# Values stationary in the expert attention: two experts in two column halves, outputs turned

### Which function is being tuned?

```python
for e in range(E):                       # E = 4, Hd = 64, S = 768, D = 384
    q = x @ wq[e]; k = x @ wk[e]; v = x @ wv[e]
    scores = np.where(causal, -1000000000.0, scale * (q @ k.transpose(0, 2, 1)))
    scores = scores - scores.max(-1, keepdims=True)
    a = np.exp(scores)
    a /= a.sum(-1, keepdims=True) + 1e-09
    ye = a @ v @ wo[e]
    for kk in range(K):                  # K = 2 experts of each token
        mask = topk[:, :, kk] == e
        out += mask[..., None] * w[:, :, kk:kk + 1] * ye
```

### What was edited?

The values become the stationary operand (64 columns) and the turned exponentials the moving one (128 columns). Experts `2a` and `2a + 1`, whose probabilities come from two successive rounds, write to the lower and the upper half of the output's partitions, product by product in turn. So weighted products are issued for two rounds together: those of the first two experts as 8 and 6 products in the third and the fourth round of the pair, those of the other two as 14 products in the first round of the next pair; `pT` gets four buffers. The outputs come out turned, so the coefficients are spread to 64 columns per expert by VectorE, turned by TensorE and copied out by ScalarE. VectorE multiplies the outputs with them, ScalarE copies the high part from the product, and VectorE subtracts it.

```diff
@@ -143,10 +143,10 @@
         xs = sb("xs", [P, NC, DM], on=px)
         px.close()
         pr = sb("pr", [P, 2, S], on=p2)
-        pT = sb("pT", [P, 2, NC + 1, P], on=p2)
+        pT_lower = sb("pT_lower", [P, 2, NC + 1, P], on=p2)
         aT_hi = sb("aT_hi", [P, KT, S], F32R, on=p2)
         aT_lo = sb("aT_lo", [P, KT, S], F32R, on=p2)
-        ysc = sb("ysc", [P, 2, E * HD], on=p2)
+        ysT = sb("ysT", [P, 2, EP, P], on=p2)
         yT_hi = sb("yT_hi", [P, 2, EP, P], F32R, on=p2)
         yT_lo = sb("yT_lo", [P, 2, EP, P], F32R, on=p2)
         ost = sb("ost", [P, 2, DM], on=p2)
...
@@ -171,6 +171,9 @@
         pa.close()
         hT_hi = sb("hT_hi", [P, FT, TF], F32R, on=p2)
         hT_lo = sb("hT_lo", [P, FT, TF], F32R, on=p2)
+        pT_upper = sb("pT_upper", [P, 2, NC + 1, P], on=p2)
+        spread = sb("spread", [P, 2, E * HD], on=p2)
+        coefT = sb("coefT", [P, 2, EP, P], on=p2)
         p2.close()
...
 
             return [(n, *step(n)[:2], kj) for n in (2 * rd, 2 * rd + 1) for kj in range(step(n)[2] + 1)]
 
+        def pT(rd):
+
+            return (pT_lower, pT_upper)[rd // 2 % 2][:, rd % 2, :, :]
+
+        NB = NC + 1
+        HALVES = range(0, (NB + 1) // 2), range((NB + 1) // 2, NB)
+
         def sequences(eng, walk):
 
             with eng.Fori(0, B - 1) as b:
...
 
 
 
-        IN_ROUNDS = 1, 2, (3, 4), (6, 7)
-        IN_FFN = 0, 2, (4, 5), (8, 10)
+        SCALED, TURNED = 1, 2
+        IN_ROUNDS = (3, 4), (6, 7)
+        IN_FFN = (3, 4), (7, 9)
 
         GATE_ROUND = 1
         GS = 11
...
@@ -809,7 +821,7 @@
             def p_out(b, rd):
 
                 act.wait_ge(pt_full, b * ROUNDS + rd + 1)
-                nc.scalar.activation(pT[:, rd % 2, 0:NC + 1:2, :],
+                nc.scalar.activation(pT(rd)[:, 0:NC + 1:2, :],
                                      tp2[:, 0, 0:(NC + 2) // 2 * P].rearrange("p (j q) -> p j q", q=P),
                                      ACT.Copy).then_inc(pt_act, 1)
 
...
                                      sc_ps[:, n % 2, 0:nb, 0:wd], ACT.Exp, bias=nmax[:, n % 2:n % 2 + 1],
                                      accum_out=rowsum[:, slot // 2 % 2, slot % 2, e:e + 1]).then_inc(p_ok, 1)
 
+            def coefs_out(b, m):
+                act.wait_ge(yt_full, b * NPAIR + m + 1)
+                act.wait_ge(ysc_ok, b * NPAIR + m)
+                nc.scalar.activation(coefT[:, :, :, :].rearrange("p s a q -> p (s a q)"), ms_ps[:, :],
+                                     ACT.Copy).then_inc(ct_ok, 1)
+
             def yt_out(b, m):
-                act.wait_ge(yt_full, b * NPAIR + m + 1)
-                nc.scalar.activation(yT_hi[:, :, :, :].rearrange("p s a q -> p (s a q)"), ms_ps[:, :],
+                act.wait_ge(ysc_ok, b * NPAIR + m + 1)
+                nc.scalar.activation(yT_hi[:, :, :, :].rearrange("p s a q -> p (s a q)"),
+                                     ysT[:, :, :, :].rearrange("p s a q -> p (s a q)"),
                                      ACT.Copy).then_inc(yt_hi, 1)
 
             def x2_out(b, slot):
...
@@ -882,6 +899,8 @@
                 for rd in range(ROUNDS):
                     m, i = divmod(2 * rd, PSTEPS)
                     if m:
+                        if i == TURNED:
+                            yt_out(b, m - 1)
                         after_pair(b, m - 1, i, IN_ROUNDS)
                     p_out(b, rd)
                     if rd + 1 < ROUNDS:
@@ -892,8 +911,12 @@
                         nc.scalar.activation(g_exp[:, :, :].rearrange("p t e -> p (t e)"),
                                              g_exp[:, :, :].rearrange("p t e -> p (t e)"),
                                              ACT.Exp).then_inc(gate_exp, 1)
+                    if m and i == 0:
+                        coefs_out(b, m - 1)
                     if m:
                         after_pair(b, m - 1, i + 1, IN_ROUNDS)
+                coefs_out(b, NPAIR - 1)
+                yt_out(b, NPAIR - 1)
                 for n in range(NPAIR * FT):
                     act.wait_ge(f1_full, b * NPAIR * FT + n + 1)
                     nc.scalar.activation(hT_hi[:, n % FT, :], sc_ps[:, n % 4 // 2, n % 2, 0:TF],
...
@@ -1060,13 +1083,14 @@
             def p_out(b, rd):
 
                 dve.wait_ge(pt_full, b * ROUNDS + rd + 1)
-                dve.tensor_copy(pT[:, rd % 2, 1:NC + 1:2, :],
+                dve.tensor_copy(pT(rd)[:, 1:NC + 1:2, :],
                                 tp2[:, 1, 0:(NC + 1) // 2 * P].rearrange("p (j q) -> p j q", q=P)).then_inc(pt_dve, 1)
 
             def coefs(b, m):
 
                 cs = b * (4 * NPAIR) + 4 * m
                 dve.wait_ge(p_ok, b * STEPS + (m + 1) * PSTEPS)
+                dve.wait_ge(yt_full, b * NPAIR + m)
                 if m == 0:
                     dve.wait_ge(gate_ok, b + 1)
                 dve.tensor_scalar(coef[:, :, :], rowsum[:, m % 2, :, :], EPS_SOFT, None,
@@ -1075,23 +1099,23 @@
                 dve.reciprocal(coef[:, :, :], coef[:, :, :]).then_inc(coef_step, 1)
                 dve.wait_ge(coef_step, cs + 2)
                 for j in range(2):
-                    dve.tensor_tensor(coef[:, j, :], coef[:, j, :], gate[:, tile_of(2 * m + j), :],
+                    dve.tensor_tensor(spread[:, j, :].rearrange("p (e d) -> p e d", e=E),
+                                      coef[:, j, :].unsqueeze(2).to_broadcast([P, E, HD]),
+                                      gate[:, tile_of(2 * m + j), :].unsqueeze(2).to_broadcast([P, E, HD]),
                                       ALU.mult).then_inc(coef_step, 1)
 
             def scaled(b, m):
 
-                dve.wait_ge(coef_step, b * (4 * NPAIR) + 4 * m + 4)
+                dve.wait_ge(ct_ok, b * NPAIR + m + 1)
                 dve.wait_ge(y2_full, b * NPAIR + m + 1)
-                if m:
-                    dve.wait_ge(yt_full, b * NPAIR + m)
-                dve.tensor_tensor(ysc[:, :, :].rearrange("p s (e d) -> p (s e) d", e=E),
-                                  yb_ps[:, :].rearrange("p (n d) -> p n d", d=HD),
-                                  coef[:, :, :].rearrange("p s e -> p (s e)").unsqueeze(2)
-                                  .to_broadcast([P, 2 * E, HD]), ALU.mult).then_inc(ysc_ok, 1)
+                dve.wait_ge(yt_lo, b * NPAIR + m)
+                dve.tensor_tensor(ysT[:, :, :, :].rearrange("p s a q -> p (s a q)"), yb_ps[:, :],
+                                  coefT[:, :, :, :].rearrange("p s a q -> p (s a q)"), ALU.mult).then_inc(ysc_ok, 1)
 
             def yt_out(b, m):
                 dve.wait_ge(yt_hi, b * NPAIR + m + 1)
-                dve.tensor_tensor(yT_lo[:, :, :, :].rearrange("p s a q -> p (s a q)"), ms_ps[:, :],
+                dve.tensor_tensor(yT_lo[:, :, :, :].rearrange("p s a q -> p (s a q)"),
+                                  ysT[:, :, :, :].rearrange("p s a q -> p (s a q)"),
                                   yT_hi[:, :, :, :].rearrange("p s a q -> p (s a q)").bitcast(F32),
                                   ALU.subtract).then_inc(yt_lo, 1)
 
...
@@ -1226,8 +1247,14 @@
                         gate_logits(b)
                     if rd == GATE_ROUND + 1:
                         gates(b)
+                    if i + 2 == PSTEPS:
+                        coefs(b, m)
                     if m:
+                        if i + 1 == SCALED:
+                            scaled(b, m - 1)
                         after_pair(b, m - 1, i + 1, IN_ROUNDS)
+                scaled(b, NPAIR - 1)
+                yt_out(b, NPAIR - 1)
                 for m in range(NPAIR):
                     for f in range(FT):
                         n = m * FT + f
@@ -1421,26 +1448,30 @@
                     last = pe.transpose(tp2[:, j % 2, o:o + P], pr[:, n % 2, kj * P:(kj + 1) * P], ident[:, :])
                 last.then_inc(pt_full, 1)
 
-            def weighted(b, rd):
-
-                m, i = divmod(rd, PSTEPS // 2)
-                pe.wait_ge(pt_act, b * ROUNDS + rd + 1)
-                pe.wait_ge(pt_dve, b * ROUNDS + rd + 1)
-                if i == 0:
+            def weighted(b, m, a, part):
+
+                first = 4 * m + 2 * a
+                pe.wait_ge(pt_act, b * ROUNDS + first + 2)
+                pe.wait_ge(pt_dve, b * ROUNDS + first + 2)
+                if a == 0 and part[0] == 0:
                     pe.wait_ge(ysc_ok, b * NPAIR + m)
-                for j, (n, slot, e, kj) in enumerate(blocks(rd)):
-                    c0 = (slot % 2 * E + e) * HD
-                    last = pe.matmul(yb_ps[:, c0:c0 + HD], pT[:, rd % 2, j, :], v_sb[:, kj, e * HD:(e + 1) * HD],
-                                     start=(i == 0 and j == 0), stop=(kj == step(n)[2]), skip_group_check=True)
-                if i == PSTEPS // 2 - 1:
+                for j in part:
+                    for h in range(2):
+                        n, slot, e, kj = blocks(first + h)[j]
+                        c0 = (slot % 2 * EP + a) * P
```

(34 more changed lines are left out.)

### Where does the old version spend its time?

One profiled execution on the slowest core, in us unless ns is written; L12 is line 12 of the kernel. 1 busy time (PEld: TensorE's weight loads), 2 busy tenths in 40 slices (PEclk: granted clock), 3 DMA queues, 4 the chain that ended last, 5 costly groups with the idle time before them and its releaser, 6 DMA issues.

```text
span 824.4 us, 18588 instructions
## 1 busy us (share of the span) xinstructions
PE 760.7 (92%) x6922; PEld 716.2 (87%) x6922; DVE 445.4 (54%) x1080; ACT 363.3 (44%) x826; POOL 135.0 (16%) x135
## 2 busy tenths in 40 slices
PE   4888898786999999999999999899999999999998
PEld 3667777675989999988989999888999998989998
DVE  5788888885856532226665222657532246664221
ACT  4667767775455422225564112455422235553211
POOL 4566656663000000000000000000000000000000
PEclk9789989999899999999999999999999999999999
DMA  6655757564100100000001000000100000000000
GB/s 166 178 136 122 203 132 203 123 139 103 35 1 2 56 13 11 20 22 1 1 1 59 20 20 1 23 1 2 58 10 11 20 20 1 1 2 1 20 20 20
DMA packets 102204, 40.77 MB, mean 49 GB/s; under 512 B 86000, under 2 KB 101488, under 8 KB 102128
## 3 DMA queue, kind: packets, MB, share of 16 engines
q1 hardware_dynamic: 101856, 38.55, 18.2%
q0 software_dynamic: 272, 1.18, 0.5%
HBM read 30.19 MB, written 9.54 MB: 48 GB/s over the span
## 4 chain that ended last, share of the span: by engine, by line
PE 75%; DVE 9%; issue 7%; ACT 6%; POOL 2%; SPq 1%; DMA 0%; ACTq 0%; POOLq 0%; DVEq 0%
PE sc_ps L1395 19%; PE tp L1511 18%; PE mx_ps L1433 8%; PE sc_ps L1526 5%; PE tp L1421 4%; PE mx_ps L1395 3%; PE tp L1395 3%; DVE grow L942 2%; PE sc_ps L1406 2%; PE sc_ps L1408 2%; DVE suf L924 2%; PE mx_ps L1526 2%; PE y_ps L1353 1%; DVE carry L979 1%; DVE at L966 1%
## 5 line engine op out<-in xcount | busy, mean ns | idle before, releaser
L899 ACT ACTIVATE hT_hi<-sc_ps 128x256 fp32r<-128x256 f32 x144 | 55.3, 384 | 203.0 <-PE sc_ps L1395 203.0
L1395 PE MATMUL sc_ps<-aT_hi,w_hi 128*128 128x256 f32 x432 | 123.5, 286 | 0.0
L1395 PE MATMUL sc_ps<-aT_hi,w_lo 128*128 128x256 f32 x432 | 122.2, 283 | 0.0
L1395 PE MATMUL sc_ps<-aT_lo,w_hi 128*128 128x256 f32 x432 | 122.2, 283 | 0.0
L707 POOL TENSOR_TENSOR rstd<-vare,power 128x1 f32<-128x1 f32 x24 | 13.2, 549 | 536.3 <-DVE vare L1105 536.3
L1237 DVE SCALAR_TENSOR_TENSOR hT_lo<-sc_ps,hT_hi 128x256 fp32r<-128x256 f32 x144 | 60.6, 423 | 72.9 <-ACT hT_hi L899 72.2
L1511 PE MATMUL tp<-w_hi,hT_hi 128*128 128x384 f32 x288 | 97.2, 338 | 0.0
L1511 PE MATMUL tp<-w_hi,hT_lo 128*128 128x384 f32 x288 | 96.7, 336 | 0.0
L1511 PE MATMUL tp<-w_lo,hT_hi 128*128 128x384 f32 x288 | 96.7, 336 | 0.0
L1057 DVE TENSOR_REDUCE nmax<-sc_ps 128x1 f32<-128x768 f32 (+2 forms) x96 | 59.4, 618 | 58.6 <-PE sc_ps L1410 58.5
L1433 PE MATMUL mx_ps<-v_sb,pT 128*128 128x64 f32 x672 | 82.5, 274 | 0.0
(11 more groups left out here) (167 smaller groups left out, 1653.8 us busy)
## 6 DMA issues: line engine op xcount, KB each, us to landing
nat_w<-in_w SPq DMA_DIRECT2D x16, 288.0 KB, 3.2
nat_k<-in_k SPq DMA_DIRECT2D x16, 288.0 KB, 3.7
nat_r<-in_r SPq DMA_DIRECT2D x16, 288.0 KB, 4.1
vc<-in_v SPq DMA_DIRECT2D x32, 144.0 KB, 3.0
stage<-in_moe_w_ch SPq DMA_DIRECT2D x6, 768.0 KB, 5.7
x_scratch<-ystage SPq DMA_DIRECT2D x16, 288.0 KB, 3.9
out<-ost SPq DMA_DIRECT2D x24, 192.0 KB, 1.9
xs<-x_scratch SPq DMA_DIRECT2D x3, 1152.0 KB, 5.5
```

Of the source, the lines that this page charges most:

```text
L899: nc.scalar.activation(hT_hi[:, n % FT, :], sc_ps[:, n % 4 // 2, n % 2, 0:TF], ACT.Relu).then_inc(h_hi, 1)
L1395: last = pe.matmul(o, a, c, start=(i == 0), stop=(i == len(ops) - 1), skip_group_check=True)
```

### How long did it take before?

| | |
|---|---|
| median of 3 runs | 826.25 us (824.05 to 829.73) |
| profiled execution, its own time | 825.94 us |
| its span | 824.4 us |
| TensorE matmul (PE) busy | 760.7 us, 92% |
| TensorE weight load (PEld) busy | 716.2 us, 87% |
| VectorE (DVE) busy | 445.4 us, 54% |
| ScalarE (ACT) busy | 363.3 us, 44% |
| mean granted TensorE clock | 0.971 of full speed |

### What happened to the run time?

New time over old: 0.9948, so faster.

The changed kernel takes 821.25 us (median of 13 runs, 818.58 to 823.0), the kernel before in the same comparison 824.97 us. The ratio is 0.9948, 95% interval 0.9934 to 0.9961: about 4 us faster, where 24 were forecast. The profiled execution has a span of 821.1 us.

A forecast was written before the change was run, and what follows sets the result against it. The prediction took TensorE to set the pace in the expert rounds. Savings of 1.4 + 2 x 2.3 = 6.0 us per sequence, four times 24 us, taken from 826.25 us gave 802 us, range 792 to 813.

The forecast's parts named there:

- the price of the weighted products: Expert rounds on TensorE: 57 ns instead of 111 ns per weighted record, 672 records in 38 us, about 36 us less.
- the rival in which the halves do not overlap: Weighted products: 114 ns each, nothing saved, new waits of about 1 us per pair, 838 us; slower by over 1%: 0.04.
- the shortest round, 2.85 us: Expert rounds: from turning the probabilities to the end of the next exponentials 2.8 us, so no round below about 2.85.
- the first pair was to save 1.4 us per sequence: First pair of each sequence: three rounds save 0.45 us each, from 3.3 us down to the shortest round, 2.85 us.
- the second pair: Pair where output mixing fills TensorE's waits: 2.9 us less TensorE work, 0.6 given back, 2.3 us saved per sequence.
- what I had allowed: Second round of the later pairs: 0.6 us given back for ScalarE and VectorE waiting on the scaled outputs.
- the third pair as 2.3 us: Third pair of each sequence: same saving as the second pair, 2.9 us less TensorE work minus 0.6 given back.
- 4 x 1.56 - 3.4: Second and third pair: TensorE's old weighted work of four rounds minus the new, put at 2.9 us less per pair.

### Why was the prediction wrong?

**The main cause.** TensorE's work was cut, but it was not the only thing that held the rounds (a round, or gap, is the time from one turning of the probabilities to the next). In the old kernel a round of the first pair was 3.4 us of TensorE's work, and at the same time a circle of 3.38 us through TensorE and ScalarE: scores, the turning issued behind them, ScalarE's copy of the turned blocks, the exponential, and the next scores. Take away weighted products and the circle stays. With 3 of 7 weighted products left out of the kernel before, and nothing else changed, 32 us of TensorE's work brought only 12 us (815.0 against 827.0 us), and the first pair's rounds stood at 3.38 3.38 3.26 3.16 us, exactly as in the changed kernel. With ScalarE's copy shortened from 0.60 to 0.28 us, the changed kernel's first rounds fell to 3.11 3.11 3.06 2.83 us, the old kernel's (after its first, unfilled one) not at all.

**Right: the price of the weighted products.** The forecast was 57 ns for a record with 64 stationary and 128 moving columns in alternating halves, continued from records of the recurrent layer with 48 and 96 moving columns (27.5 and 45 ns). Measured: 28 records in 1.68 us, 60 ns, against 111 ns; busy time 82.5 to 44.6 us. So the rival in which the halves do not overlap, 114 ns each, is out. The Trainium skill's page "TensorEngine Tiling (Array Packing)", section "When to Use Tiling", advises just this exchange of stationary and moving operand for 64 streamed columns, and as to the price the trace agrees. The Trainium skill's section "PSUM Bottleneck" of the same page says that after a fourfold speedup of TensorE the copy out of PSUM may become the bottleneck; here, from 111 to 60 ns, ScalarE's copy out of PSUM was one link of the circle, and five of eleven rounds fell by 0.2 to 0.3 us when it was shortened.

**Wrong: the shortest round, 2.85 us.** This is the step that failed. I measured from a turning to the end of the exponentials it needs (2.8 us) and let the next turning start there. But TensorE issues a full set of scores ahead of each turning, and these scores wait for the first of the two exponentials: they start 2.50 us after the turning (395.92 to 398.42 in the changed kernel), and the next turning follows 0.88 us after the start of its scores (395.04 to 395.92), together 3.38 us. It was in the code (scores before turning, with a wait on the exponential two steps back) and in the timeline of the old kernel, where such scores waited 1.32 us behind a round without weighted products. The Trainium skill, "TensorE: Matmul & The Clock Gate", section "Step-by-step: what each phase is for", says that matmuls stay in program order; the trace agrees: in the changed kernel both exponentials of a turning had ended at 395.34, and it started at 395.92, behind the scores. So the first pair was to save 1.4 us per sequence and saved 0.24.

**Wrong by a factor of two: the second pair.** Forecast 2.3 us, measured 1.23 (16.98 to 15.75 us for its four rounds). The first round kept its length (4.08 to 4.06): it now carries 28 records of 60 ns for 14 of 111 ns, and TensorE has no wait in it. The second lost its 14 records and went from 5.72 to 4.79; TensorE stands still in it for some 0.6 us until the low part of the outputs is there, which is what I had allowed. The loss is in the third and the fourth round. Their weighted products shrank from 14 records each to 16 and 12 cheaper ones (60 ns for 111), some 1.4 us less work, but the rounds only went from 3.56 to 3.36 and from 3.62 to 3.54 us. Here I had set no shortest round at all. In the changed kernel (start, duration, instruction, idle time before it; the turnings of these rounds start at 411.19, 414.55 and 418.09):

```profile
407.34 0.68 DVE L1117 TENSOR_TENSOR yT_lo<-ysT,yT_hi 128x512 fp32r<-128x512 f32 x1
...
408.08 0.45 PE L1422 MATMUL mx_ps<-wo_hi,yT_hi 128*128 128x384 f32 x1 [0.44 <-DVE yT_lo L1117]
...
411.19 0.93 PE L1448 MATMUL tp<-ident,pr 128*128 128x128 f32 x7
...
414.55 0.93 PE L1448 MATMUL tp<-ident,pr 128*128 128x128 f32 x7
...
416.60 0.55 DVE L1080 TENSOR_REDUCE nmax<-sc_ps 128x1 f32<-128x384 f32 x1
...
417.18 0.58 ACT L834 ACTIVATE pr<-sc_ps,nmax 128x384 f32<-128x384 f32 x1 [0.40 <-DVE nmax L1080]
...
418.09 0.95 PE L1448 MATMUL tp<-ident,pr 128*128 128x128 f32 x7 [0.38 <-ACT pr L834]
```

With 3 of 7 weighted products left out of the kernel before, these two rounds took 3.35 and 3.54 us, the same as here, so it is not the new schedule that holds them. The shorter copy took 0.2 us off the third and nothing off the fourth. In the fourth the turning waits for an exponential and that for VectorE's row maximum; this is read from the rows and was not tested by moving anything.

**Missed: the end of the rounds.** I did not look at it, but counted the third pair as 2.3 us for all its rounds. Its first three saved 1.18 us, and from its last turning to the first feed-forward matmul the kernel takes 5.88 us instead of 4.09. The old kernel hid the wait for the normalised outputs behind weighted products; the new order put the turning of the coefficients, which needs them, ahead of the products. Exchanging the two in the changed kernel brought that stretch to 4.26 us and the time to 815.15 from 821.25 us, more than the whole change had brought. It is also most of the 8 us by which the changed kernel lies behind the old one with its weighted products merely thinned out.

The sum, per sequence: forecast 1.4 + 2 x 2.3 = 6.0 us, measured 0.24 + 1.23 + 1.18 - 1.79 = 0.86 us. Of the 20 us that are missing in all, 6 to 7 are the order at the end; with it mended the kernel gains 11.8 us (815.15 against 826.96), half of the forecast, and most of the other half is what the rounds did not give. A slip of the forecast's arithmetic is small beside that: 4 x 1.56 - 3.4 is 2.84 and not 2.9, and 56 records at 57 ns are 3.2 us and not 3.4. The direction was right, the change one sixth of the forecast.

### What carries over to other kernels?

An engine at 96% in a stage may still have a second limit right beneath it: before counting a saving, follow the whole circle that returns to the same buffer, with everything that an in-order engine issues between its members, and compare it with the engine's own work per round (here 3.38 against 3.40 us). When a filler becomes cheaper, look where it used to hide a wait, and let it stay ahead of the instruction that waits. And a step that is moved off one circle may land in another: the exponential before the copy shortened one and lengthened the next.

### What did the runs show of the hardware?

Three things, all small. fp32 records with a 64-column stationary, issued in pairs to alternating column halves, followed each other after 60 ns at 128 moving columns in the expert rounds, where the granted clock was 1.00, that is 2.4 GHz (45 ns at 96 and 27.5 ns at 48 columns in the recurrent layer of the kernel before, granted clock 1.00 there too); the records themselves show 276 to 280 ns. At a granted clock of 0.50, that is 1.2 GHz, the same records followed each other after 106 ns (22 of them from 730.16 us, in the changed kernel with the short copy). And a ScalarE copy out of PSUM took 0.60 us for 512 and 0.28 us for 128 elements per partition.
